# Windowed attention, MLP and mixture of experts in one kernel: attention scores of two batches issued together, the turn and its split a batch later

## The diff under test

The scores of batches n+2 and n+3 are issued together on TensorE for even n; the turn of a batch, its high half on ScalarE and its low half on VectorE come one batch later than before, the low half now written ahead of the mask in its step. The 1e-9 stands in a column beside each sum, and a reduction over the two columns takes the place of an addition of two tiles. TensorE's loop begins with the fifth batch, and the turns of the last two batches stand between products of the MLP's second hidden tile.

```diff
-        s_min, s_sum, s_inv = (short_mem.place("s_" + n, [P, BUFS, 4], F32) for n in ["min", "sum", "inv"])
-        eps = short_mem.place("eps", [P, 4], F32)
+        s_min, s_inv = (short_mem.place("s_" + n, [P, BUFS, 4], F32) for n in ["min", "inv"])
+
+        s_sum = short_mem.place("s_sum", [P, BUFS, 4, 2], F32)
...
-                                   accum_out=s_sum[:, buf, u:u + 1]).then_inc(s_exp, 1)
+                                   accum_out=s_sum[:, buf, u, 0:1]).then_inc(s_exp, 1)
...
                         mlp_relu(0, 0, True)
-                    if n >= 1:
-                        s_high(n - 1)
+                    if n >= 2:
+                        s_high(n - 2)
                 mlp_high(0, 0, True)
+                s_high(BATCHES - 2)
                 mlp_relu(0, 1, True)
                 s_high(BATCHES - 1)
...
-            then(dve.memset(eps[:, :], 1e-9))
+            then(dve.memset(s_sum[:, :, :, 1:2], 1e-9))
...
-                dve.tensor_tensor(s_inv[:, buf, :], s_sum[:, buf, :], eps[:, :], ALU.add).then_inc(s_added, 1)
+                dve.tensor_reduce(s_inv[:, buf, :], s_sum[:, buf, :, :], AX.X, ALU.add).then_inc(s_added, 1)
...
                 for n in range(BATCHES):
+                    if n >= 3:
+                        s_low(n - 3)
                     if n + 2 < BATCHES:
                         s_mask(n + 2)
...
                         mlp_square(0, 0, True)
-                    if n >= 1:
-                        s_low(n - 1)
+                s_low(BATCHES - 3)
                 mlp_low(0, 0)
+                s_low(BATCHES - 2)
                 mlp_square(0, 1, True)
                 s_low(BATCHES - 1)
...
-                def step(n, lap=0):
-
-                    if not isinstance(lap, int) or n + 2 < BATCHES:
-                        s_score(n + 2, lap)
+                def step(n):
+
                     if n == BATCHES - 2:
 
                         pe.wait_ge(x_lo_done, PB * DC)
...
-                    if not isinstance(lap, int) or n + 1 < BATCHES:
-                        s_transpose(n + 1, lap)
-                    if n >= 1:
+                    if n + 1 < BATCHES:
+                        s_transpose(n + 1)
+                    s_turn(n - 2)
+                    s_output(n)
+
+                def two_steps(n, lap=0):
+
+                    s_score(n + 2, lap)
+                    s_score(n + 3, lap)
+                    s_transpose(n + 1, lap)
+                    if n >= 2:
+                        s_turn(n - 2, lap)
+                    s_output(n, lap)
+                    s_transpose(n + 2, lap)
+                    if n >= 2:
                         s_turn(n - 1, lap)
-                    s_output(n, lap)
-
-                step(0)
-                step(1)
+                    s_output(n + 1, lap)
+
+                two_steps(0)
+                two_steps(2)
                 with pe.Fori(0, 3) as lap:
-                    for n in range(2, 2 + LAP):
-                        step(n, lap)
-                for n in range(2 + 3 * LAP, BATCHES):
-                    step(n)
-                layer1(0, 1, True, range(4))
+                    for n in range(4, 4 + LAP, 2):
+                        two_steps(n, lap)
+                step(BATCHES - 2)
+                step(BATCHES - 1)
+                layer1(0, 1, True, range(2))
+                s_turn(BATCHES - 2)
+                layer1(0, 1, True, range(2, 4))
                 s_turn(BATCHES - 1)
                 layer1(0, 1, True, range(4, 3 * DC))
```

## What the kernel has to compute

```python
# q, k, v: (2, 8, 768, 64); n_sink = 4, window = 128
scores = scale * np.matmul(q, k.transpose(0, 1, 3, 2))
rel = pos[:, None] - pos[None, :]
keep = (pos[None, :] < n_sink) | ((rel >= 0) & (rel < window))
scores = np.where(keep, scores, -1e9)
a = np.exp(scores - scores.max(-1, keepdims=True))
a = a / (a.sum(-1, keepdims=True) + 1e-9)
x = np.matmul(a, v)                    # then (1536, 512)
g = np.maximum(x @ w_in, 0.0) ** 2     # MLP
x = g @ w_out                          # then the experts, top 2 of 8
```

## Where the time went without the edit

| | before |
|---|---|
| median of three runs | 709.91 us (709.6 to 711.34) |
| the profiled execution's own time | 711.62 us |
| its span | 709.8 us |
| granted TensorE clock, mean | 0.995 |
| TensorE busy over the span | 696.9 us (98%) |
| VectorE, ScalarE, GpSimd busy | 318.8, 280.0, 119.5 us |
| 40 to 60 us: TensorE, VectorE, ScalarE, GpSimd busy | 19.64, 19.24, 14.69, 14.90 us |
| ScalarE idle before exponentials, 20 to 80 us | 14.1 us, ended by VectorE's mask |

### Profiler output for the unedited kernel

The page is one execution under the profiler, slowest core; times in us unless marked ns, Lnnn a source line. Parts: engine busy times, 40 slices in busy tenths (PEclk is TensorE's granted clock), DMA queues, the critical chain, the costliest instruction groups (busy, mean ns, idle before and its releaser), DMA issues.

```text
span 709.8 us, 12450 instructions
## 1 busy us (share of the span) xinstructions
PE 696.9 (98%) x4976; PEld 623.0 (88%) x4976; DVE 318.8 (45%) x790; ACT 280.0 (39%) x563; POOL 119.5 (17%) x137
## 2 busy tenths in 40 slices
PE   8999999999999999999999999999999999999995
PEld 7888878888788887888889889999999999999984
DVE  6899845422313423124656164625344352625310
ACT  4777734322222223122632162535344444535310
POOL 4178000000000040000604211011110203021122
PEclk9999999999999999999999999999999999999999
DMA  8899309930000030004515809091735638181133
GB/s 252 255 326 294 116 8 367 388 110 1 0 1 1 0 122 1 0 1 150 194 46 217 245 9 316 5 306 24 270 66 191 145 93 232 47 286 25 24 40 47
DMA packets 40099, 92.63 MB, mean 130 GB/s; under 512 B 6762, under 2 KB 7018, under 8 KB 40042
## 3 DMA queue, kind: packets, MB, share of 16 engines
q1 hardware_dynamic: 33368, 78.21, 32.3%
q0 software_dynamic: 6528, 13.66, 9.5%
q10 hardware_dynamic: 146, 0.00, 0.0%
HBM read 67.03 MB, written 24.82 MB: 129 GB/s over the span
## 4 chain that ended last, share of the span: by engine, by line
PE 85%; ACT 7%; DVE 5%; issue 1%; POOL 1%; POOLq 0%; DVEq 0%
PE ps L1673 21%; PE ps L1480 18%; PE ps L1567 17%; PE ps L1706 15%; PE ps L1689 6%; ACT s_probs L687 4%; DVE s_probs L983 2%; PE ps L1659 2%; PE ps L1718 1%; ACT s_probsT L693 1%; PE ps L1575 1%; PE ps L1594 1%; PE ps L1588 1%; DVE s_inv L1016 1%; PE ps L1450 1%
## 5 line engine op out<-in xcount | busy, mean ns | idle before, releaser
L619 POOL DMA_INDIRECT out<-y_sb,meta_tok x32 | 52.2, 1631 | 262.7 <-ACT y_sb L856 143.0
L1208 DVE TENSOR_TENSOR w_lo<-w_raw,w_hi 128x2048 fp32r<-128x2048 f32 x36 | 82.5, 2291 | 27.1 <-ACT w_hi L794 27.0
L1269 DVE SCALAR_TENSOR_TENSOR hT_lo<-ps,hT_hi 128x416 fp32r<-128x416 f32 (+2 forms) x64 | 37.8, 592 | 118.2 <-ACT hT_hi L830 118.2
L993 DVE SCALAR_TENSOR_TENSOR g_sb<-ps,g_sb 128x512 f32<-128x512 f32 x48 | 33.2, 692 | 119.5 <-ACT g_sb L707 119.2
L707 ACT ACTIVATE g_sb<-ps 128x512 f32<-128x512 f32 x48 | 28.7, 597 | 142.1 <-PE ps L1480 140.7
L1567 PE MATMUL ps<-w_hi,gT_hi 128*128 128x512 f32 x184 | 72.5, 394 | 0.5 <-DVE gT_lo L1005 0.3
L1567 PE MATMUL ps<-w_lo,gT_hi 128*128 128x512 f32 x184 | 72.5, 394 | 0.0
L1567 PE MATMUL ps<-w_hi,gT_lo 128*128 128x512 f32 x184 | 71.5, 389 | 0.0
L1706 PE MATMUL ps<-hT_hi,w_hi 128*128 128x416 f32 x192 | 69.5, 362 | 0.0
L830 ACT ACTIVATE hT_hi<-ps 128x416 fp32r<-128x416 f32 (+2 forms) x64 | 33.1, 517 | 92.0 <-PE ps L1673 91.9
L794 ACT ACTIVATE w_hi<-w_raw 128x2048 fp32r<-128x2048 f32 x36 | 68.9, 1915 | 0.0
(11 more groups left out here) (188 smaller groups left out, 1223.7 us busy)
## 6 DMA issues: line engine op xcount, KB each, us to landing
w_raw<-w SPq DMA_DIRECT2D x32, 1024.0 KB, 9.3
v_sb<-v SPq DMA_DIRECT2D x8, 832.0 KB, 5.1
expert_rows<-pad_rows SPq DMA_DIRECT2D x24, 262.0 KB, 8.5
xg<-expert_rows SPq DMA_DIRECT2D x24, 212.9 KB
w_raw<-w_in SPq DMA_DIRECT2D x4, 1024.0 KB, 8.9
w_raw<-w_out SPq DMA_DIRECT2D x4, 1024.0 KB, 9.4
out<-pad_rows SPq DMA_DIRECT2D x16, 256.0 KB, 9.2
vt_sb<-v_tail SPq DMA_DIRECT2D x8, 480.0 KB, 7.0
```

Source lines behind the costliest of these rows:

```text
L619: pool.indirect_dma_start(out=out, out_offset=bass.IndirectOffsetOnAxis(ap=meta_tok[0:rows, s, t:t + 1], axis=0), in_=y_sb[0:rows, n % 2, ...
L993: dve.scalar_tensor_tensor(g_sb[:, b, :], ps[:, l1_bank(f, first), :], 0.0, g_sb[:, b, :], ALU.max, ALU.mult)\
L1208: dve.tensor_tensor(piece(w_lo, s, i), piece(w_raw, s, i), piece(w_hi, s, i).bitcast(F32), ALU.subtract).then_inc(ready, 1)
L1269: dve.scalar_tensor_tensor(hT_lo[:, fs[0]:fs[-1] + 1, cols], ps[:, H_BANKS[i % 3], 0:len(fs) * n].rearrange("p (f s) -> p f s", s=n), 0.0, ...
```

## On the chip

New time over old: 1.0146, so slower.

The changed kernel takes 721.19 us (median of four runs, 719.74 to 723.13) against 710.45 us of the kernel before (median of four runs): a ratio of 1.0146, 95% interval 1.0126 to 1.0165. By this ratio, which is estimated from all runs and is not the quotient of the two medians, it is about 10.4 us slower. The traced execution spans 721.4 us, against 709.8 us before.

The account below looks back on a forecast made before the run. The prediction took a ring of waits between ScalarE and VectorE to hold attention's pace. Its terms, -0.85 +1.2 -0.4 +0.6, summed to about +0.5 us, giving 710.4 us, range 708.2 to 712.2.

Parts of the forecast that it names:

- The ring of ScalarE and VectorE: Attention: exponentials, high half, low half and next mask wait on each other in a circle; undisturbed pace stays near 3.44 us a batch.
- the stretching of the addition: Attention, VectorE: adding 1e-9 took 1.18 us, ending with GpSimd's subtraction; a one-operand reduction should escape, saving about 0.85 us over the stage.
- The forecast's lower rival: Attention: later output finds slack in VectorE, the 1.2 us falls away, start and additions give 708.6 us; faster had chance 0.16.
- Later outputs: Attention: every second transpose and output product comes 1.07 us later; part delays low half and mask, 0.06 us a batch, 1.2 us.
- The earlier fourth score: Start of attention: the fourth score, issued earlier, saves some 0.4 us.
- The second turn at the end: End of attention: two turns instead of one stand between the next stage's first products; the second costs an estimated 0.6 us.

## Looking back

### Why the prediction was wrong

**The main cause.** The change makes TensorE ask for the first scores of head pairs 3 and 5 (batches 9 and 15, as three batches share the k of a pair) before their k has landed. Scores of an odd batch now stand directly behind those of the even one, about 3 us sooner than before, but the loads of q and k are still issued behind v of the pair before and a 1 MB piece of MLP weights. For pair 3 the kernel before had k 1.1 us ahead of its use (landed 35.9, used 37.01 us); the changed kernel wanted it at 34.1 and got it at 38.0. Of that swing of 5.0 us, 2.9 come from the earlier use, 0.3 from a later issue and 1.8 from a slower transfer. TensorE stood still 4.1 and 2.3 us, its granted clock fell to 0.50 (1.2 GHz instead of 2.4) for a few us behind each, and the output products came 10.3 us late in the traced execution, which with the 1.4 us at the end of attention is the whole of its longer span (721.4 against 709.8 us). The runs bear it out: with nothing but scores together, the kernel before went from 711.5 to 719.06 us (ratio 1.0100), and with q and k issued ahead of v and weights in that kernel to 714.75 us (1.0047); the changed kernel itself went from a ratio of 1.0146 to 1.0085 with the loads ahead. That gives back about 4 us and not 10, because of the second cause.

**A second cause, which the trace of the changed kernel hides.** With the loop moved from the third to the fifth batch and nothing else, the kernel took 714.61 us against 710.88 (ratio 1.0056). TensorE stood still for 2.21 us in the middle of a group of scores, in the first pass of the loop, and a packet of the instruction queue began within 0.3 us ahead of it; that instructions came late is inferred from this. Once the waits for k were taken out of the changed kernel, standstills of the same kind appeared in it, 2.6 and 2.05 us. With the scores of the changed kernel asked for one batch at a time again it still took 716.5 us, a ratio of 1.0081, and its trace has 4.1 and 1.3 us of them.

By these runs the loss splits into about 4 us of late k, 4 us of late instructions and 1.4 us at the end of attention, 9.4 of the 10.4 us measured. The end is read from traces: from the last output product to the MLP's second layer it was 6.3 us in all four kernels with two turns there, and 4.8 to 4.9 in all seven with one. The parts overlap, as one wait hides the other, and each ratio has an interval of some 2 us to either side, so the split is rough: late k and late instructions weigh about the same.

**Point by point.**

- *The ring of ScalarE and VectorE keeps its pace of 3.44 us.* Right: where nothing stood still, masks came 3.44 and 3.45 us apart after the change too.
- *The reduction escapes the stretching of the addition.* Right: all 24 reductions took 145 to 149 ns, where the additions took 147 to 1205 ns. The Trainium skill, SBUF — State Buffer, section "Who interferes with whom", says that a VectorE instruction with two SBUF inputs contends with a GpSimd instruction that reads SBUF, and that this reduction never does; the trace agrees with 1205 against 149 ns at the longest. The 0.85 us that this was to save was not measured by itself. The forecast's lower rival, 708.6 us, takes this term and the start and leaves out the 0.6 us for the end; with it the sum gives 709.3.
- *Later outputs cost 1.2 us through the ring.* Not seen: between the standstills the lateness hardly grew (5.36 us at batch 7, 5.62 at batch 11) or not at all (10.34 at batches 13 and 23), where 0.06 us a batch would have made 0.6 us over the last ten.
- *The earlier fourth score saves 0.4 us at the start.* The output of batch 1 came 0.26 us earlier, that of batch 5 at the same time: nothing was kept.
- *The second turn at the end costs 0.6 us.* The size was off: the two turns waited 0.95 and 0.56 us, and the lateness grew from 10.34 to 11.77 us, by 1.4 us.
- *The step that failed* is the sum's silent premise that k is there whenever scores are issued. The prediction moved scores forward on TensorE and asked who waits for the scores, but not what the scores wait for. The rows to ask were at hand: the loads of k in the trace before took 9.1 to 10.6 us to land behind weights, and pair 3's came 1.1 us ahead of use, while the change asked for it about 3 us sooner. The sum had this wait at nothing; the traced execution stood still 4.1 and 2.3 us for it, and with loads as they were it cost 4.3 us over loads ahead (719.06 against 714.75 us). The place of the loop was not weighed at all, and cost 3.7 us by itself.

What stays open, first: with scores together in the kernel before, q and k issued ahead and the loop left in place, 3.3 us (ratio 1.0047) stay. One standstill of 1.7 us without a wait is part of them; what of the rest is the order of work itself, and what the loads ahead, which alone measured a ratio of 1.0022 (0.9996 to 1.0048), is not separated.

Second: with three quarters of the first MLP weights left out the changed kernel still took 719.03 us against 710.75 for the kernel before with the same omission. Its traced execution, 713.53 us, was the fastest of five, with k landing in 7.8 us instead of 11.8; what held up the others is not known. Weights do go with the landing: the k of the last pair, with no piece of weights ahead of it, took 7.3 us before and 7.5 after the change. But the runs show only that k comes late, and by inference instructions, not that the volume of weights is the reason of the loss.

### What to carry to other kernels

Before work is moved forward on an engine, look up when each load that it reads was issued and landed, and compare the margin with the shift: here 1.1 us of margin met a shift of 2.9 us. An order of loads that has margin for one order of work is part of that order, and has to move with it. In a loop, what is written out ahead of it counts too: its first pass is where TensorE stood still without a wait here, and moving it by two batches cost about as much as the late data (3.7 and 4.3 us).

### What the hardware showed that was not expected

- A standstill with no wait in the program, in the middle of a group of identical products, points to late instructions. It was seen in six of the kernels run, eight times, 1.2 to 4.1 us long; whatever its length, a 16 KiB packet of the instruction queue had begun 2.4 to 2.8 us before work went on. In the kernel before, no packet of that size was seen on that queue from 40.5 to 82.5 us, during the second and third pass of the loop, and TensorE did not stand still for one. The Trainium skill, Runtime: NRT & Kernel Launch, section "Instruction fetch mechanics", says that instructions come in blocks of 16 KiB over a DMA queue while the block before is executed, at a cost "mostly hidden". The size agrees (36 packets, 0.59 MB); hidden it was not in the kernel whose loop alone was moved, with 2.21 us.
- Two standstills of nearly one length left the clock differently: behind 2.3 us in the changed kernel the granted clock was 0.50 from 64 to 68 us, behind 2.4 and 2.3 us in the kernel before with scores together and its loop moved to the fifth batch it stayed at 1.00. Why is not shown.
